# Expert weights in eight transfers of 384 KB in place of two of 1.5 MB

**Profile.** How to read it: one execution, slowest core, us unless ns; L and a number is a source line. 1 busy time by engine, 2 the same in 40 slices (tenths; PEclk the granted TensorE clock), 3 DMA queues, 4 the chain that set the end, 5 groups by cost and what they waited for, 6 DMA issues and landing times. The chain is left out here.

```text
span 1497.5 us, 26564 instructions
## 1 busy us (share of the span) xinstructions
PE 1186.0 (79%) x7793; PEld 1070.3 (71%) x7794; DVE 778.0 (52%) x1397; ACT 463.1 (31%) x867; POOL 463.2 (31%) x416
## 2 busy tenths in 40 slices
PE   0005877655887479999999945899999999999997
PEld 0004776644887358989999935798888989899996
DVE  7989699988333774422222259824253342522221
ACT  4107433147222412323232332222222222222221
POOL 2108423039010123332232200224243433433331
PEclk9999678778899579999999977899999999999998
DMA  9202573212676323111110033123414132211110
GB/s 290 52 0 92 164 247 75 71 60 87 180 198 174 127 95 117 32 37 36 37 37 22 9 131 130 43 70 124 146 63 138 57 132 91 99 61 59 54 37 1
DMA packets 106855, 137.56 MB, mean 92 GB/s; under 512 B 60678, under 2 KB 82909, under 8 KB 106288
## 3 DMA queue, kind: packets, MB, share of 16 engines
q1 hardware_dynamic: 86960, 89.54, 19.7%
q0 software_dynamic: 15520, 37.89, 7.8%
q10 hardware_dynamic: 4320, 9.44, 1.9%
HBM read 100.66 MB, written 35.78 MB: 91 GB/s over the span
## 5 line engine op out<-in xcount | busy, mean ns | idle before, releaser
L1158 PE MATMUL G<-WH,hH 128*128 x688 | 240.4, 349 | 9.9 <-DVE hL L1526 9.9
L1158 PE MATMUL G<-WLr,hH 128*128 x688 | 233.4, 339 | 0.0
L1158 PE MATMUL G<-WH,hL 128*128 x688 | 233.1, 339 | 0.0
L1142 PE MATMUL G<-WH,xH 128*128 x516 | 215.0, 417 | 16.7 <-DVE xL L1519 11.2
L1142 PE MATMUL G<-WLr,xH 128*128 x516 | 206.8, 401 | 0.0
L1142 PE MATMUL G<-WH,xL 128*128 x516 | 206.6, 400 | 0.0
L1247 ACT ACTIVATE hH<-TH 128x512 fp32r<-128x512 f32 x172 | 93.5, 596 | 354.9 <-PE TH L1167 354.9
L1252 ACT ACTIVATE room<-G 128x512 f32<-128x512 f32 x172 | 102.9, 598 | 279.5 <-PE G L1142 279.5
L1073 POOL DMA_INDIRECT xg<-x,idx x86 | 110.4, 1284 | 215.5 <-PE TX L1129 111.6
L1519 DVE TENSOR_TENSOR xL<-TX,xH 128x384 fp32r<-128x384 f32 x86 | 47.9, 556 | 245.5 <-ACT xH L1242 245.0
L1158 PEld LDWEIGHTS G<-WH,hH 128*128 128x128 f32 x688 | 129.9, 189 | 12.0 <-issue 12.0
(11 more groups left out here) (268 smaller groups left out, 2020.0 us busy)
## 6 DMA issues: line engine op xcount, KB each, us to landing
WL<-in_moe_w_dram SPq DMA_DIRECT2D x20, 1536.0 KB
k_scaled<-stage SPq DMA_DIRECT2D x32, 288.0 KB, 2.1
WL<-in_moe_w_dram ACTq DMA_DIRECT2D x6, 1536.0 KB
KN<-k_scaled SPq DMA_DIRECT2D x21, 288.0 KB, 3.8
WL<-in_a_re_dram SPq DMA_DIRECT2D x16, 288.0 KB, 4.8
WL<-in_a_im_dram SPq DMA_DIRECT2D x16, 288.0 KB, 5.7
WL<-in_q_dram SPq DMA_DIRECT2D x2, 2304.0 KB, 11.8
WL<-in_k_dram SPq DMA_DIRECT2D x2, 2304.0 KB, 14.2
```

The source lines that it names most:

```text
L1142: m = pe.matmul(G1[j][:], x[:, k * 128:(k + 1) * 128], w[:, bass.ds(slot, 1), at], start=(n == 0), stop=(n == 3 * KD - 1))
L1158: m = pe.matmul(G2[:, 0:DM], x[:, k * 128:(k + 1) * 128], w[:, bass.ds(slot, 1), at], start=(n == 0), stop=(n == 3 * KF - 1))
```

**Starting point.**

| what | value |
|---|---|
| time, median of 3 runs (range) | 1501.69 us (1500.37 to 1507.44) |
| the profiled execution: its time / its span | 1499.21 us / 1497.5 us |
| mean granted TensorE clock, share of full speed | 0.917 |
| TensorE busy, 570 to 870 us (tiles of layer 1) | 296.15 of 300 us |
| TensorE busy, 940 to 1497 us (tiles of layer 2) | 536.11 of 557 us |
| VectorE busy, 940 to 1497 us | 203.84 us |
| GB/s moved, 940 to 1497 us | 79 |
| weight transfers of 1536 KB, on SyncE's queue / on ScalarE's | 20 / 6 |

**Task.**

```python
def _moe_ref(x, modality_id, w_gate, modality_bias, w1, w2):      # N, D = 3072, 384; E, F = 8, 1024
    logits = x @ w_gate + modality_bias[modality_id]
    e_idx = np.argmax(logits, axis=1)
    ...                                                           # gate_w: softmax at e_idx
    for e in range(E):
        mask = e_idx == e
        h = np.maximum(x[mask] @ w1[e], 0.0)
        out[mask] = gate_w[mask, None] * (h @ w2[e])

def _moe2_ref(x, w_gate, w_noise, noise, w1, w2):
    noisy_logits = x @ w_gate + np.log1p(np.exp(x @ w_noise)) * noise
    ...                                                           # top2, top2_w
    for e in range(E):
        for k in range(2):
            mask = top2[:, k] == e
            h = np.maximum(x[mask] @ w1[e], 0.0)
            out[mask] += top2_w[mask, k, None] * (h @ w2[e])
```

**Modification.** A constant `SHARES = 4` is added. An expert's w1 goes in four transfers, each of a quarter of its columns: the contiguous run in DRAM is 256 elements in place of 1024. Its w2 goes in four, each of two of its eight blocks of 128 rows, where the contiguous run stays 384 elements. Each transfer adds 16 to the semaphore, so that an expert counts 128 in place of 32, and every wait on it is rewritten: for w1 half of that, for w2 all.

The loads within the loops, those of experts 3 to 7 of a layer, wait before each transfer for the one ahead (`alone=True`). Those ahead of layer 2's loop wait only before the first of w1's four and the first of w2's four. Those during attention don't wait beyond what they did.

```diff
-LOADED = 32
+SHARES = 4
+LOADED = 2 * 16 * SHARES
...
-def load_expert(sp, WL, s_w, G, w1, w2, paced=True):
+def load_expert(sp, WL, s_w, G, w1, w2, paced=True, alone=False):
...
-    for n, (to, of) in enumerate(((to1, w1_v), (to2, w2_v))):
-        if G and n == 0 or paced:
+    for n in range(2 * SHARES):
+        if G and n == 0 or alone or paced and n == SHARES:
             sp.wait_ge(s_w, LOADED * G + 16 * n)
-        sp.dma_start(to, of).then_inc(s_w, 16)
+        if n < SHARES:
+            part = slice(n * F // SHARES, (n + 1) * F // SHARES)
+            sp.dma_start(to1[:, :, part], w1_v[:, :, part]).then_inc(s_w, 16)
+        else:
+            part = slice((n - SHARES) * KF // SHARES, (n - SHARES + 1) * KF // SHARES)
+            sp.dma_start(to2[:, part], w2_v[:, part]).then_inc(s_w, 16)
...
-                    load_expert(sp, WL, s_w, e0 + e, *experts)
+                    load_expert(sp, WL, s_w, e0 + e, *experts, alone=True)
...
-                    act.wait_ge(s_w, LOADED * (G + 1) - (0 if first or n else 16))
+                    act.wait_ge(s_w, LOADED * (G + 1) - (0 if first or n else LOADED // 2))
...
-                step(dve.tensor_scalar(jt[:, 3, :], jt[:, 1, :], float(LOADED), float(LOADED * (e0 + 1) - 16), ALU.mult, ALU.add))
+                step(dve.tensor_scalar(jt[:, 3, :], jt[:, 1, :], float(LOADED), float(LOADED * (e0 + 1) - LOADED // 2), ALU.mult, ALU.add))
...
-                        dve.wait_ge(s_w, w1_there + 16)
+                        dve.wait_ge(s_w, w1_there + LOADED // 2)
```

**Outcome.** New time over old: 0.9979, so close to no change.

| | before | with the change |
|---|---|---|
| median of 20 runs (range) | 1500.86 us (1498.8 to 1507.44) | 1497.91 us (1492.22 to 1502.73) |
| ratio, 95% interval | | 0.9979 [0.9969, 0.9988] |
| the profiled execution: its time / its span | 1499.21 / 1497.5 us | 1497.61 / 1495.9 us |
| mean granted TensorE clock | 0.917 | 0.921 |

The change makes the kernel 0.2% faster, some 3 us. That is a small difference of two larger ones, and the instructions that scale an expert's rows (lines 1536 and 1539, after the change 1542 and 1545) serve as marks for each stage. The first fence is from the kernel before, the second from the kernel after; both are the list of the instructions that touch the tile of those rows, with shortest, median and longest duration in ns, then the first and the last start in us.

The account below looks back on a forecast made before the run. It took TensorE to set the pace in the expert loops, busy 536.11 of 557 us in layer 2. From 1501.7 us, 3 to 5 gained and 1 to 2 given back, about 2.7 less, gave 1499 us, range 1490 to 1511.

Parts of the forecast that it names:

- Its mechanism: Expert loops: with 384 KB in flight in place of 1.5 MB, small gathers sharing the DMA engines are held up less.
- both terms of its sum: Whole kernel: 3 to 5 us gained at the expert loads, 1 to 2 us of it given back.
- 0.5 to 1 us for each of seven loads: Expert loops: estimated gain at each load from gathers held up less, put at 3 to 5 us in all.
- What was given back: Outside the gain: 1 to 2 us lost to the transfers' smaller pieces elsewhere and the longer load.
- ScalarE's issues in attention: Attention: 18 more transfers at three places, about 0.5 us each, counted as nothing because ScalarE then sat idle 5.5 us.
- The deadline: Last load: at 3.5 us a share, w1 lands after 14 us and w2 after 28 us, both in time.
- The strongest way to slower: Expert loops: shares take 5 us each, w2 lands after 40 us, giving 1517 us; slower by over 0.5% had chance 0.13.

**Why the prediction was right.**

The forecast was 1499 us from 1501.7, no difference beyond 0.5%; measured were 1497.9 from 1500.9 us. Its mechanism holds, but both terms of its sum were too small, and that 1499 came so close is in part luck: the loops gained 6 us (4 to 8 by the interval) where 3 to 5 were forecast, and 3 to 6 us were given back elsewhere where 1 to 2 were. The forecast of 3 to 5 us doesn't follow from its own terms either, since 0.5 to 1 us for each of seven loads is 3.5 to 7 us. Its terms come out as follows.

- **The main cause: the gathers of layer 2 are no longer held up behind 1.5 MB.** The forecast was that TensorE's 9.9 us of waits for hL, the low part of the activations that VectorE computes between its other work, would shrink, by 0.5 to 1 us for each of seven loads. They shrank to 5.5 us: before, TensorE waited 0.7 to 1.0 us at each of layer 2's five loads, and after at none. Layer 2's tiles went from 529.0 to 524.9 us, 0.8 us for each load. Behind those loads a scatter landed after 2.2 to 2.6 us in place of 4.6 to 5.2, and the gather that waits for it after 3.1 to 3.5 us in place of 5.7 to 6.2. VectorE's waits for the gather of the rows added up so far fell from 87.4 to 41.8 us, of which TensorE saw a tenth (4.3 us). With the eight transfers in the loops alone the kernel took 1493.4 us, 0.9959 [0.9946, 0.9973] of before. With them everywhere else and two big ones in the loops it took 1504.9 us. Cutting the load without the wait between the pieces loses: the same shares four at a time took 1524.2 us. It is the small amount in flight that helps, not the small transfer. A load in turn also moves at half the rate (w1 in 12.9 us in place of 6.2), and no run separates the two.
- **Layer 1's two loads gave nothing.** The forecast counted seven loads; TensorE's waits for hL in layer 1 were 3.7 us before and 3.6 us after. Layer 1 has no gather of rows added up so far between its scatter and its scaling.
- **What was given back was undersized.** It was set at 1 to 2 us. It is 3 us by the ratios with the eight transfers in the loops alone (0.9959) and with the whole change (0.9979), and 5 us by the medians, 6 by the ratio, where it was measured by itself (1504.9 against 1499.7 us, 1.0041). The forecast looked for it first in ScalarE's issues in attention, at 0.5 us each, and counted them as covered. Eight of them took 5.2 to 6.2 us an expert and at two of the three experts ScalarE's next work began only behind them; that they cost no time was right all the same: with seven issues an expert in attention, w1 in runs of 4 KB, the kernel took 1493.4 us. The cost is that w1 split by columns has runs of 1 KB: in attention alone, with five issues an expert, that brought the kernel from 1493.4 to 1497.3 us. At each step of attention VectorE waits for a small swap between partitions; these waits add up to 62.0 us before and 66.5 us after the change, 63.8 us with seven issues and runs of 4 KB.
- **The deadline.** The forecast was 14 us for w1 and 28 us for w2, with VectorE asking at 25.6 and 33.9 us. Measured in the last load: 12.9 and about 26 us, asked for at 24.6 and 33.0 us; in layer 2's slowest load w1 took 14.7 us. The strongest way to slower, shares of 5 us each, didn't come: a share took 3.2 to 3.7 us with gathers between.

A swap before the change and after, on VectorE's timeline in attention, both right behind the second expert's transfers at 424.14 and 425.52 us (before, then after):

```profile
424.60 0.54 DVE L681 TENSOR_TENSOR X<-W,Z 96x384 f32<-96x384 f32 x1
431.92 0.55 DVE L689 TENSOR_TENSOR sq<-XS,Gx 96x384 f32<-96x384 f32 x1 [6.77 <-DMA XS<-X]
```

```profile
426.13 0.55 DVE L682 TENSOR_TENSOR X<-W,Z 96x384 f32<-96x384 f32 x1
434.52 0.56 DVE L690 TENSOR_TENSOR sq<-XS,Gx 96x384 f32<-96x384 f32 x1 [7.85 <-DMA XS<-X]
```

From the state being written to the swapped copy being read it is 7.3 us before and 8.4 us after. A single swap scatters by more than that between executions. The two swaps behind each of the three loads together are steadier: their six waits add up to 33.4 to 34.0 us in three kernels with w1 in one transfer, 34.4 us with three transfers in runs of 4 KB, and 37.5 to 37.9 us in four kernels with runs of 1 KB. That is about the 4 us that the runs of 1 KB cost the kernel.

**What to carry to other kernels.**

Where a large load has time to spare and shares the DMA engines with small transfers that a loop waits for in turn, cut it and let each piece wait for the one ahead. Keep the contiguous runs long, by blocks of rows and not by columns: in attention the cut by columns cost 4 us and the cut by rows nothing that could be measured. Cut only where it pays: here the same cut was worth 6 us in the loops and cost 3 to 6 us outside. The two together, pieces by rows that each wait for the one ahead, were not run. Count the gain by what the limiting engine waits, not by the waits of the engine that the transfer holds up: 45.6 us less of VectorE's were 4.1 us.

**What the runs showed of the hardware.**

- A held-up gather can cost twice. With four shares in flight a gather of the next tile's rows came late, TensorE stood still for 2.12 and 1.36 us, and its granted clock then fell to 0.50, the 1.2 GHz level: the next product took 6.8 us in place of 4.3. Each load's w1 landed after 7.3 to 7.9 us in place of 6.2 to 6.5 us, and layer 2's tiles took 20.9 us more. At another load gaps of 1.25 and 1.31 us with 0.55 us of work between them were followed by the same 0.50, and at the third load gaps of 1.55 and 1.27 us were not (1.00 from 1155 to 1170 us).
- The same 1.5 MB in flight cost more as several transfers than as one. With w1 in three transfers of 512 KB at once and w2 in four of 384 KB, all in long runs, the kernel took 1509.6 us against 1499.5 us. VectorE's longest wait for a gather was 8.0 us, against 6.9 and 7.4 us in two kernels with one transfer at a time, while the sum of these waits was no longer (86.6 against 87.4 and 93.9 us). The gather of the next tile's rows landed 5.4 to 7.1 us after its issue, against 4.9 to 5.8 us in those two kernels, and TensorE waited for it 3.1 us in layer 2's loop, where it had not waited before.
- The Trainium skill, page "DMA: Bandwidth & Descriptors", section "Queues, rings and completion order", says that a DMA engine takes turns between its queues, one packet at a time. If that alone set the time, a gather of 128 rows on GpSimd's queue should, as we read the rule, land well ahead of a 1.5 MB load on SyncE's. In the trace of the kernel before, a gather issued at 1274.24 us, 1.05 us behind the w2 transfer, landed 6.0 us after its issue, about when w2 was due by w1's 6.2 us; the median gather landed in 3.1 us. The measurement doesn't show the protection that the rule suggests.
